# Moving phi, the clamp and the softmax weights within the pair step of an attention and mixture-of-experts kernel

### What does this kernel compute?

```python
scores = scale * np.matmul(q, k.transpose(0, 1, 3, 2))
scores = np.where(causal, -1000000000.0, scores)
scores = scores - scores.max(-1, keepdims=True)
a = np.exp(scores)
a /= a.sum(-1, keepdims=True) + 1e-09
local = np.matmul(a, v)

def phi(x):
    return np.where(x > 0, x, np.exp(x) - 1.0) + 1.0
q_p = phi(q)
mem_ret = np.einsum('bhsd,bhde->bhse', q_p, M_prev)
mem_norm = np.einsum('bhsd,bhd->bhs', q_p, z_prev)[..., None] + 1e-06
mem_out = mem_ret / mem_norm
g = 1.0 / (1.0 + np.exp(-beta))[None, :, None, None]
return (g * mem_out + (1 - g) * local).astype(np.float32)
# then: routed experts (8, 512 -> 1024 -> 512), and a dense layer (512 -> 2048 -> 512)
```

### What was edited?

- phi is computed in block 0 of its pair step (block 1 in the first step), not in block 3 (block 4 in the last step). GpSimd's `k_rest` of the next pair waits for it.
- The clamp of q at zero is done by ScalarE (`Relu`) right after its exponential, no longer by GpSimd.
- `weights_l` of a pair is done in block 2 of the next step, no longer in block 4 of its own (except for the last pair). Its step with two tensors becomes two `tensor_scalar` steps, one for each head, and `inv_l` loses an axis.
- TensorE does `average` of value tile 0 together with that of tile 1 in block 1, after the scores of block 2, and then `average_first`; it was done at the end of block 0.
- In blocks 2 and 3 the two mask products follow each other at the end of `score`.
- phi and ot_sb are padded with zeros to 640 columns, and `back` always works on 128 rows.

```diff
--- before.py
+++ after.py
@@ -96,7 +96,7 @@
         onesb = sb("onesb", [P, P], BF16)
         zeros = sb("zeros", [P, DM], F32)
         gates = sb("gates", [P, 2, H], F32)
-        inv_l = sb("inv_l", [P, PAIRS, QT, 2], F32)
+        inv_l = sb("inv_l", [P, PAIRS, 2], F32)
         inv_g = sb("inv_g", [P, PAIRS, 2], F32)
         shift = sb("shift", [P, 2], F32)
         wgo_sb = sb("wgo_sb", [P, CD, 2 * E], F32)
@@ -155,12 +155,12 @@
         q_sb = sb("q_sb", [P, 2, S], F32)
         v_sb = sb("v_sb", [P, 2, QT, P], F32)
         mz_sb = sb("mz_sb", [P, 2, 2, D + 1], F32)
-        phi = sb("phi", [P, 2, S], F32)
+        phi = sb("phi", [P, 2, QT * P], F32)
         prob = sb("prob", [P, 2, 1024], F32)
         nmx = sb("nmx", [P, 2, 2], F32)
         sums = sb("sums", [P, 2, QT, 2], F32)
         wts = sb("wts", [P, 2, QT, 4], F32)
-        ot_sb = sb("ot_sb", [P, S], F32)
+        ot_sb = sb("ot_sb", [P, QT * P], F32)
         mixed = sb("mixed", [P, 2, 4, D], F32)
         pt = sb("pt", [P, 2, 2, QT - 1, S], F32)
         pt_last = sb("pt_last", [P, 2, 2, D], F32)
@@ -516,6 +516,7 @@
 
                 p = n % 2
                 pool.wait_ge(rounded, n * 2 + 1)
+                pool.wait_ge(phi_ok, n)
                 pool.tensor_tensor(k_lo[:, p, :, :], k2_sb[:, p, :, :], k_hi[:, p, :, :].bitcast(F32), ALU.subtract).then_inc(k_split, 1)
 
             def q_rest(n):
@@ -540,11 +541,6 @@
                     last.then_inc(part_lo, 1)
                 return last
 
-            def relu_q(n):
-
-                pool.wait_ge(q_exp, n + 1)
-                pool.tensor_scalar(q_sb[:, n % 2, :], q_sb[:, n % 2, :], 0.0, None, ALU.max).then_inc(q_relu, 1)
-
             def add(n, i):
 
                 t, R = n * QT + i, rows(i)
@@ -563,8 +559,6 @@
                                         in_=x_sb[0:R, b % 2 * QT + i, :], in_offset=None).then_inc(scattered, 16)
 
             for n in range(NP + 2):
-                if n < NP:
-                    relu_q(n)
                 if n >= 2:
                     add(n - 2, QT - 1)
                 for q in LOW_AHEAD.get(n, ()):
@@ -720,6 +714,8 @@
                 if n:
                     act.wait_ge(phi_ok, n)
                 act.activation(qexp[:, :], q_sb[:, n % 2, :], ACT.Exp).then_inc(q_exp, 1)
+                act.wait_ge(q_exp, n + 1)
+                act.activation(q_sb[:, n % 2, :], q_sb[:, n % 2, :], ACT.Relu).then_inc(q_relu, 1)
 
             def route_exps(a, z):
 
@@ -911,6 +907,8 @@
             dve.memset(m_ps[:, LOGITS:LOGITS + 2 * E * QT], 0.0).then_inc(l_clear, 1)
             dve.memset(ones_e[:, :], 1.0)
             dve.memset(sums[:, :, :, :], 1.0)
+            dve.memset(phi[:, :, S:QT * P], 0.0)
+            dve.memset(ot_sb[:, S:QT * P], 0.0)
             dve.memset(shift[:, 0:1], -1.0 / 3.0)
             dve.memset(shift[:, 1:2], -SMALL).then_inc(dve_step, 1)
             dve.wait_ge(dve_step, 1)
@@ -968,8 +966,9 @@
                 dve.wait_ge(exped, 2 * (n + 1) * QT)
                 dve.tensor_copy(sums[0:D, p, last, 1:2], sums[D:P, p, last, 0:1]).then_inc(wts_l, 1)
                 dve.wait_ge(wts_l, 3 * n + 1)
-                dve.scalar_tensor_tensor(wts[:, p, :, 0:2], sums[:, p, :, :], 1e-9, inv_l[:, n % PAIRS, :, :], ALU.add, ALU.mult
-                                         ).then_inc(wts_l, 1)
+                for h in range(2):
+                    each = dve.tensor_scalar(wts[:, p, :, h], sums[:, p, :, h], 1e-9, inv_l[:, n % PAIRS, h:h + 1], ALU.add, ALU.mult)
+                each.then_inc(wts_l, 1)
                 dve.wait_ge(wts_l, 3 * n + 2)
                 dve.reciprocal(wts[:, p, :, 0:2], wts[:, p, :, 0:2]).then_inc(wts_l, 1)
 
@@ -991,7 +990,7 @@
             def phis(n):
 
                 dve.wait_ge(q_relu, n + 1)
-                dve.scalar_tensor_tensor(phi[:, n % 2, :], qexp[:, :], 1.0, q_sb[:, n % 2, :], ALU.min, ALU.add).then_inc(phi_ok, 1)
+                dve.scalar_tensor_tensor(phi[:, n % 2, 0:S], qexp[:, :], 1.0, q_sb[:, n % 2, :], ALU.min, ALU.add).then_inc(phi_ok, 1)
 
             rc = [0]
 
@@ -1068,8 +1067,7 @@
             dve.tensor_scalar(gates[:, :, :], gates[:, :, :], 1.0, None, ALU.add).then_inc(dve_step, 1)
             dve.wait_ge(dve_step, 5)
             dve.tensor_copy(inv_g[:, :, :], gates[:, 0, :].rearrange("p (n h) -> p n h", h=2))
-            dve.tensor_copy(inv_l[:, :, :, :], gates[:, 1, :].rearrange("p (n h) -> p n h", h=2)[:, :, None, :].to_broadcast([P, PAIRS, QT, 2])
-                            ).then_inc(dve_step, 1)
+            dve.tensor_copy(inv_l[:, :, :], gates[:, 1, :].rearrange("p (n h) -> p n h", h=2)).then_inc(dve_step, 1)
             dve.wait_ge(dve_step, 6)
             for n in range(NP + 2):
                 b, half = divmod(n, PAIRS)
@@ -1101,8 +1099,10 @@
                         mix(n - 1, 2)
                     if n < NP:
                         move_a(m)
-                    if n < NP and i == (3 if n < NP - 1 else 4):
+                    if n < NP and i == (1 if n == 0 else 0):
                         phis(n)
+                    if i == 2 and 1 <= n < NP:
+                        weights_l(n - 1)
                     if i == 3 and 1 <= n <= NP:
                         mix(n - 1, 1)
                     if i == 4 and n == NP - 1:
@@ -1111,7 +1111,7 @@
                         mix(n - 1, 3)
                     if i == 4 and n == NP - 1:
                         move_first(n)
-                    if i == 4 and n < NP:
+                    if i == 4 and n == NP - 1:
                         weights_l(n)
                     if i == 4 and n == NP - 1:
                         mix(n - 1, QT - 1)
@@ -1345,9 +1345,10 @@
                         a = i * P + h * (S + 2 * D)
                         mm(s_heads(p, i)[:, h, :], flat[:, a:a + P], k_hi[:, b, h, 0:W], start=i >= 2 or h == 0, stop=False)
                         mm(s_heads(p, i)[:, h, :], flat[:, a:a + P], k_lo[:, b, h, 0:W], start=False, stop=False)
-                        if i >= 2:
+                    if i >= 2:
+                        for h in range(2):
                             last = mm(s_ps[p][h][:, i * P:W], identb[:, :], maskb[:, :], start=False, stop=True)
-                    if i < 2:
+                    else:
                         last = mm(s_heads(p, i)[:, :, i * P:W], identb[:, :], maskb[:, None, :].to_broadcast([P, 2, P]),
                                   start=False, stop=True)
                 else:
@@ -1458,7 +1459,7 @@
 
             def back(n, i):
 
-                t, p, R = n * QT + i, n % 2, rows(i)
+                t, p = n * QT + i, n % 2
                 if i == 0:
                     pe.wait_ge(phi_ok, n + 1)
                     pe.wait_ge(first_moved, n + 1)
@@ -1468,9 +1469,9 @@
                         pe.wait_ge(mixed_dve, t - 1)
                     if i >= 2 and n == NP - 1:
                         pe.wait_ge(mixed_dve, t - QT + 1)
-                mm(mix_ps(n, i)[0:R, 2 * (D + 1):4 * (D + 1)], phi[:, p, i * P:i * P + R],
+                mm(mix_ps(n, i)[:, 2 * (D + 1):4 * (D + 1)], phi[:, p, i * P:(i + 1) * P],
                    mz_sb[:, p, :, :].rearrange("p h d -> p (h d)"), start=True, stop=True)
-                pe.transpose(mix4(n, i)[0:R, 0:2, 0:D], ot_sb[:, i * P:i * P + R], ident[:, :]).then_inc(mixed_pe, 1)
+                pe.transpose(mix4(n, i)[:, 0:2, 0:D], ot_sb[:, i * P:(i + 1) * P], ident[:, :]).then_inc(mixed_pe, 1)
 
             def turn_in(round, k):
                 pe.wait_ge(xin_ok[k % XIN], round * 16 + 16)
@@ -1492,7 +1493,11 @@
                     if i == 0 and n >= 2:
                         back(n - 2, QT - 1)
                     if 1 <= n <= NP:
-                        if i == 1:
+                        if i == 1 and n < NP:
+                            average(n - 1, [0, 1])
+                            average_first(n - 1)
+                        if i == 1 and n == NP:
+                            average(n - 1, [0])
                             average_first(n - 1)
                             average(n - 1, [1])
                         if i == 2:
@@ -1520,8 +1525,6 @@
                     if n < NP:
                         turn(m)
                     if 1 <= n <= NP:
-                        if i == 0:
-                            average(n - 1, [0])
                         if i == 3:
                             back(n - 1, 1)
                         if i == 4:
```

### What did one profiled run look like?

How to read it: one execution, slowest core, us unless ns; L and a number is a source line. 1 busy time by engine, 2 the same in 40 slices (tenths; PEclk the granted TensorE clock), 3 DMA queues, 4 the chain that set the end, 5 groups by cost and what they waited for, 6 DMA issues and landing times.

```text
span 1005.2 us, 16736 instructions
## 1 busy us (share of the span) xinstructions
PE 978.6 (97%) x5424; PEld 811.9 (81%) x5425; DVE 650.6 (65%) x1254; ACT 501.5 (50%) x1050; POOL 465.1 (46%) x333
## 2 busy tenths in 40 slices
PE   7999999899989999999999999999999999999998
PEld 4667767576768888888888878999999999999997
DVE  4787676877866544444444448777777777777664
ACT  5877677677531412002220156565565565655653
POOL 4665585667684985205735157232332322322222
PEclk8999999999999999999999999999999999999999
DMA  9554464462674935215571210010010110100000
GB/s 215 139 146 131 119 198 129 138 210 82 229 256 150 360 126 169 84 42 197 206 307 42 73 54 0 2 64 0 2 63 1 32 32 1 63 1 1 32 1 32
DMA packets 51015, 103.73 MB, mean 103 GB/s; under 512 B 7424, under 2 KB 16640, under 8 KB 50432
## 3 DMA queue, kind: packets, MB, share of 16 engines
q1 hardware_dynamic: 35216, 58.06, 19.7%
q10 hardware_dynamic: 12816, 35.33, 9.7%
q0 software_dynamic: 2912, 9.44, 2.8%
HBM read 82.62 MB, written 20.19 MB: 102 GB/s over the span
## 4 chain that ended last, share of the span: by engine, by line
PE 83%; DVE 9%; DMA 2%; issue 2%; POOL 1%; ACT 1%; SPq 1%; DVEq 0%; ACTq 0%; POOLq 0%
PE scores L1655 6%; PE scores L1657 6%; PE scores L1656 6%; PE average L1563 4%; PE average L1565 4%; PE average L1564 4%; PE scores L1554 4%; PE scores L1553 4%; PE average L1444 4%; PE scores L1552 4%; PE average L1672 2%; PE mix L1673 2%; PE turned L1672 2%; PE average L1673 2%; PE turned L1673 2%
## 5 line engine op out<-in xcount | busy, mean ns | idle before, releaser
L643 POOL TENSOR_TENSOR g_lo<-g,g_hi 128x384 fp32r<-128x384 f32 x96 | 98.0, 1020 | 274.9 <-ACT g_hi L865 274.3
L606 POOL TENSOR_TENSOR ring<-ring 128x2048 fp32r<-128x2048 f32 x28 | 128.2, 4628 | 94.0 <-ACT ring L794 77.5
L794 ACT ACTIVATE ring<-ring 128x2048 fp32r<-128x2048 f32 x28 | 52.2, 1908 | 175.9 <-PE average L1565 75.7
L1655 PE MATMUL scores<-yt_hi,w_in_hi 128*128 128x384 f32 x384 | 131.1, 341 | 1.7 <-DVE yt_lo L1298 1.7
L1657 PE MATMUL scores<-yt_hi,w_in_lo 128*128 128x384 f32 x384 | 129.5, 337 | 0.0
L855 ACT ACTIVATE sq<-scores 128x384 f32<-128x384 f32 x96 | 47.2, 491 | 164.2 <-PE scores L1657 164.2
L1656 PE MATMUL scores<-yt_lo,w_in_hi 128*128 128x384 f32 x384 | 128.8, 335 | 0.0
L1290 DVE COPY_PREDICATED ser<-big,th 128x384 f32<-128x384 int32 x96 | 119.2, 1241 | 3.3
L1285 DVE TENSOR_TENSOR ser<-ser,sq 128x384 f32<-128x384 f32 x96 | 55.9, 582 | 95.9 <-ACT ser L858 95.9
L669 ACT ACTIVATE prob<-scores,nmx 128x128 f32<-128x128 f32 (+3 forms) x128 | 66.4, 526 | 46.3 <-DVE nmx L945 46.0
L1552 PE MATMUL scores<-ring,xt_hi 128*128 x200 | 80.8, 404 | 1.4 <-DVE xt_lo L1137 0.8
(11 more groups left out here) (291 smaller groups left out, 2494.5 us busy)
## 6 DMA issues: line engine op xcount, KB each, us to landing
ring<-in_w ACTq DMA_DIRECT2D x12, 2048.0 KB, 9.5
q_sb<-in_qt SPq DMA_DIRECT2D x46, 288.0 KB, 4.1
k_sb<-in_kt SPq DMA_DIRECT2D x32, 288.0 KB, 4.2
xin<-x_sorted SPq DMA_DIRECT2D x27, 256.0 KB, 2.7
y_sorted<-y_sb SPq DMA_DIRECT2D x25, 256.0 KB, 2.3
v_sb<-in_v SPq DMA_DIRECT2D x16, 256.0 KB, 2.7
ring<-in_w SPq DMA_DIRECT2D x8, 512.0 KB, 5.0
ring<-in_w SPq DMA_DIRECT2D x2, 2048.0 KB, 10.0
```

The source lines that it names most:

```text
L606: pool.tensor_tensor(ring[:, ring_at(k), 1, part], ring[:, ring_at(k), 1, part].bitcast(F32), ring[:, ring_at(k), 0, part].bitcast(F32), A ...
L643: pool.tensor_tensor(g_lo[:, t % GRING, :], g32[:, t % 2, :], g_hi[:, t % GRING, :].bitcast(F32), ALU.subtract).then_inc(g_lo_ok, 1)
L1655: mm(ff_h(t), w_h, yt_hi[:, j % 2, c, :], start=c == 0, stop=False)
```

### How long did it take before?

| | before |
|---|---|
| time, median of 3 runs | 1007.68 us (1006.66 to 1008.74) |
| profiled execution: time, span | 1007.01 us, 1005.2 us |
| granted TensorE clock, mean | 0.991 |
| TensorE busy | 978.6 us (97%) |
| TensorE weight loads | 811.9 us (81%) |
| VectorE busy | 650.6 us (65%) |
| ScalarE busy | 501.5 us (50%) |
| GpSimd busy | 465.1 us (46%) |

### Did it help?

About level: a run takes 0.35% more time than it did.

The changed kernel is slower: 1010.78 us median (1008.34 to 1012.67) against 1007.41 us (1005.78 to 1009.42) for the kernel before, a ratio of 1.0035 (95% interval 1.0027 to 1.0043). That is about 3.4 us lost where 8.8 us were forecast as a gain.

What follows compares the result with a forecast made beforehand. VectorE's chain was taken to bound the pair steps, with the split limiting the gain: 0.7 us in each of 14 full steps, 9.8 us, less about 1 us in the first, 8.8 us, giving 998.9 us, range 992.5 to 1005.5.

Steps and rivals of the forecast that it cites:

- the term for the weights in their new place: Attention pair steps: the weights move to a block in which VectorE waits for scores and should cost nothing.
- the limit of the step: After the change the split limits: GpSimd's query subtraction, 2.69 us, ends at 190.07, the next pair's scores start at 190.17.
- phi out of the fourth block and into the first: Pair steps: takes 0.67 us off VectorE's chain; most of it counted as paid in the first block, ahead of the third maximum.
- The weights' 0.70 us off the end of the step: Fifth block: the weights' three operations, 0.70 us, no longer delay the maximum and the mix that releases the next average.
- the net: Each of 14 full pair steps of attention: 0.7 us gained after phi's cost in the first block.
- The clamp and the later average: Clamp: costs ScalarE at most 0.68 us, while waiting for maxima; average: lets the third block's scores start before the mix.
- The rival that was named: phi and clamp delay third maximum, scaling, query subtraction and next scores, 0.4 us in each of 15 steps: 1013.7 us; slower 0.08.
- The loss of about 1 us forecast for the first step: First pair step: the key subtraction now waits for phi, costing about 1 us.

Runs made afterwards that it cites:

- the version with the lowest time: The changed kernel with the weights in block 2 ahead of the copy, those of the last three pairs in block 4 of their own step: 992.27 us.

### Why was the prediction wrong?

**Main cause.** The change put the softmax weights of a pair into block 2 of the next pair step, behind VectorE's copy of the transposes. There GpSimd's query subtraction (2.66 us) had just begun, and VectorE's steps on the weights, ten numbers per row, waited for its end: 2.4 to 2.7 us in place of 0.36 us, in eight pair steps. In a ninth, near the end of attention, they took 3.10 us beside GpSimd's splitting of expert weights. VectorE could take no maximum meanwhile, and ScalarE and TensorE waited behind it. With the weights alone put back into their own block the kernel took 994.95 us, not 1010.78. With the weights alone moved in the kernel before, it took 1018.30 us, where that kernel took 1007.41. With the weights left where the change put them and the subtraction cut into four instructions, so that the hold is shorter, it took 1002.69 us.

**The step that failed** is the term for the weights in their new place, which was put at nothing: they "move to a block in which VectorE waits for scores and should cost nothing". It measured 15.8 us, the difference between 1010.78 and 994.95. The step looked at VectorE's idle time alone. What it needed was what runs beside them, and the prediction had that in hand: it named GpSimd's query subtraction from 187.38 to 190.07 us as the limit of the step, and that is in the block to which the weights went. The kernel before even shows such a wait. In its first pair step phi, an operation of 0.75 us elsewhere, began while a query subtraction was under way and took 1.18 us (timeline of the kernel before):

```profile
21.37 2.64 POOL L529 TENSOR_TENSOR q_st<-q_sb,q_st 64x1152 fp32r<-64x1152 f32 x1 [0.97 <-ACT q_sb L715]
...
23.45 1.18 DVE L994 SCALAR_TENSOR_TENSOR phi<-qexp,q_sb 128x576 f32<-128x576 f32 x1
```

The subtraction ended at 24.01 us, and phi 0.62 us after that.

**The shared ports.** In the held steps the weights' steps ended within 0.2 us of the end of a GpSimd instruction, whether that was 2.66, 1.41 or 0.8 us long. The Trainium skill, "SBUF — State Buffer", section "Who interferes with whom", says that VectorE and GpSimd share one pair of ports to SBUF, that a VectorE instruction with two SBUF inputs or in a two-port mode (which `tensor_scalar` can enter) contends for it, and that "Whoever issues first gets the shared pair for the whole instruction". The traces here agree, with a hold of up to 2.66 us behind a subtraction of 2.66 us. Two cases go beyond it. Beside GpSimd's instructions of 1.27 us on expert weights, one behind the other, a single step was held for 2.98 us, over more than one of them. And with the clamp on GpSimd the weights' two steps took 0.98 us in most pair steps and ended in the middle of the clamp.

The hold also works the other way. Where phi stands in the first block, GpSimd's addition of 64x128 takes 1.10 us beside it, and 0.45 us where nothing of the kind runs (timeline of the version with the weights in their own block):

```profile
56.11 1.10 POOL L551 TENSOR_TENSOR x_sb<-mixed 64x128 f32<-64x128 f32 x1 [1.74 <-DVE mixed L987]
56.15 0.74 DVE L993 SCALAR_TENSOR_TENSOR phi<-qexp,q_sb 128x576 f32<-128x576 f32 x1
```

By the profile the addition starts 0.04 us ahead, but it is the one that gets longer, by 0.65 us in each of fourteen pair steps. In one pair step of the changed kernel the addition was 0.10 us ahead: it took 0.46 us, and phi 0.97. That fits an order of issue that decides which of the two is held; starts 0.04 us apart in the profile are too close to tell it. This loss of GpSimd time did not keep the version shown from being 12.4 us faster than the kernel before.

**One step to two made it worse where GpSimd's work was divided.** With the subtraction in two halves the two single-tensor steps still took 2.65 us, as each waiting for one half would give; a single step with two tensors took 1.27 us, and the kernel 1001.15 us instead of 1010.50. With the subtraction whole, both forms cost about the same (1009.51 us with the old form, 1010.78 with the new).

**phi out of the fourth block and into the first: right in sign.** It was forecast that this takes 0.67 us from the stretch in which VectorE ends last and pays most of it back in the first block. With phi put back alone, the version that took 994.95 us took 1003.00. Little was paid back, so this term was sized too small: a version with the weights in the first block too, ahead of phi, had plain pair steps (the mean of the third to the fifth) of 12.70 us, like those of the version with the lowest time.

**The weights' 0.70 us off the end of the step: right in sign, once they are not held.** In the plain steps, where the kernel before takes 14.23 us, the version with the weights in their own block takes 13.49, and the one with them ahead of the copy in block 2 takes 12.68. Together that is 1.55 us, where the net was put at 0.7 us. Over the whole kernel the gain was 12.4 us with the weights in their own block and 15.1 us in the lowest version (992.27 us), where the full steps were forecast to bring 9.8. So the sum without the hold was too small even though the outcome lay on the other side.

**The clamp and the later average were given no gain of their own.** The clamp was called at most a cost of 0.68 us in ScalarE's waiting time. With it back on GpSimd the 994.95 us became 999.11, and with the average of tile 0 back at its old place 998.57. Both are gains of 2 to 4 us, measured less sharply than that of phi. What the clamp on GpSimd costs is in part the same kind of hold as the main cause: the weights' two steps then took 0.98 us in place of 0.49 in plain pair steps, and these were 0.49 us longer.

**The rival that was named did not happen.** It was that phi and the clamp delay the third maximum and through it the next scores, at 0.4 us a step, which gave 1013.7 us. That this is near the 1010.78 measured is chance. With phi and the clamp where the change put them and only the weights elsewhere, the kernel is 1.2% faster than before.

**What stays open.** The loss of about 1 us forecast for the first step, where the key subtraction waits for phi, was not measured by itself. The fifth block's maximum of the first pair step came 1.5 us later in the changed kernel. In the kernels run here it starts between 21.5 and 23.6 us. The three with the clamp on GpSimd have the lowest values (21.5 to 21.9), one of them with the wait for phi; the eleven with the clamp on ScalarE start at 22.2 or later, one of them without that wait. So if the first step pays something, these profiles, one each, point to the clamp and not to the wait. After the same maximum of the last pair step, the first product with expert weights came 18.0 us later in the changed kernel, 16.7 us later in the kernel before and 16.2 us later in the version with the lowest time. But that version needed 754.4 us from there to its end, and the kernel before 751.7, so part of what it gained in attention was lost behind it. What lies between was not traced.

### What carries over to other kernels?

A slot in which an engine is idle is free only if nothing that runs beside it uses what the moved work needs: before moving a small VectorE operation on SBUF data, look at which GpSimd instruction is under way there, and put it into the pause between two of them. In eight of the nine held steps here the price was the rest of the GpSimd instruction, whatever the size of the operation; beside instructions one behind the other it was more than one of them, and a second such VectorE instruction paid again. An operation whose longest time is ten times its median is a sign to look for.

### What did the hardware show that was not expected?

- A VectorE step on 5 numbers per row took up to 2.97 us in the changed kernel, and the median of the same line was 0.23 us. With the weights ahead of phi in the first block one such step took 5.08 us.
- Not every step from SBUF to SBUF is held: beside the subtraction a copy of one number on 64 rows took 0.15 us and a reciprocal of 128x10 0.22 us, and copies from PSUM (128x384, 0.56 us) ran at their usual length.
- Between the pieces of the divided subtraction one VectorE step got in, and the next waited for the following piece (1.42 us for two steps beside pieces of 0.8 us). Between GpSimd's instructions of 1.27 us on expert weights none got in: one step waited 2.98 us, to the end of their run. Why is open.
- Dividing the GpSimd subtraction into four cost GpSimd little (3.08 us for 2.66) and brought the kernel with the misplaced weights from 1010.78 to 1002.69 us.
